# Attention and two dense blocks on one core: the transposition of a head's remainder columns as the first job of the next head's first slot, instead of the last job of its own head's last slot

**Trace summary.** The page is one execution under the profiler, slowest core; times in us unless marked ns, Lnnn a source line. Parts: engine busy times, 40 slices in busy tenths (PEclk is TensorE's granted clock), DMA queues, the critical chain, the costliest instruction groups (busy, mean ns, idle before and its releaser), DMA issues.

```text
span 1105.7 us, 22500 instructions
## 1 busy us (share of the span) xinstructions
PE 1064.1 (96%) x7680; PEld 1009.5 (91%) x7680; DVE 551.0 (50%) x1478; ACT 529.3 (48%) x1224; POOL 549.9 (50%) x869
## 2 busy tenths in 40 slices
PE   5988899999999999999999899999999999999998
PEld 4887888999999999999999899989899899898997
DVE  6777777768677777677776321332112122121120
ACT  6666667666666666576665432314123132141230
POOL 6566658656657666576575212554133142241431
PEclk9999999999999999999999999999999999999999
DMA  6334321212121212121310400500100001001000
GB/s 187 86 85 114 83 68 39 56 50 56 34 72 29 62 44 57 44 62 29 77 29 23 169 17 24 194 11 30 39 9 28 26 12 38 9 28 38 9 10 20
DMA packets 84296, 58.00 MB, mean 52 GB/s; under 512 B 63472, under 2 KB 72176, under 8 KB 83696
## 3 DMA queue, kind: packets, MB, share of 16 engines
q1 hardware_dynamic: 84208, 56.88, 18.6%
HBM read 38.27 MB, written 9.44 MB: 43 GB/s over the span
## 4 chain that ended last, share of the span: by engine, by line
PE 87%; DVE 4%; issue 3%; ACT 2%; POOL 2%; DMA 1%; SPq 0%; ACTq 0%; POOLq 0%
PE tr_ps L635 18%; PE acc_ps L555 18%; PE sc_ps L618 17%; PE acc_ps L567 9%; PE acc_ps L540 6%; PE sc_ps L487 6%; PE tr_ps L501 5%; PE acc_ps L587 4%; PE acc_ps L516 2%; DVE prob L863 1%; DVE neg_max L849 1%; PE acc_ps L525 1%; PE acc_ps L542 1%; DVE w3t_lo L910 1%; POOL x_lo L1035 1%
## 5 line engine op out<-in xcount | busy, mean ns | idle before, releaser
L1055 POOL TENSOR_TENSOR g_lo<-gate,g_hi 128x256 fp32r<-128x256 f32 x144 | 107.8, 751 | 244.5 <-ACT g_hi L825 244.4
L989 POOL TENSOR_SCALAR prob<-prob,row_inv,p_add 128x576 f32<-128x576 f32 (+1 forms) x160 | 133.6, 835 | 131.5 <-DVE row_inv L878 131.5
L816 ACT ACTIVATE sig<-sc_ps 128x256 f32<-128x256 f32 x144 | 55.4, 384 | 256.4 <-PE sc_ps L618 256.4
L618 PE MATMUL sc_ps<-u_hi,wi_hi 128*128 128x256 f32 x576 | 162.1, 281 | 1.4 <-DVE gate L960 1.4
L618 PE MATMUL sc_ps<-u_lo,wi_hi 128*128 128x256 f32 x576 | 162.0, 281 | 0.0
L618 PE MATMUL sc_ps<-u_hi,wi_lo 128*128 128x256 f32 x576 | 161.8, 281 | 0.0
L555 PE MATMUL acc_ps<-x_hi,w_hi 128*128 128x288 f32 x512 | 156.1, 305 | 5.5 <-POOL x_lo L1035 3.6
L555 PE MATMUL acc_ps<-x_lo,w_hi 128*128 128x288 f32 x512 | 150.8, 294 | 0.0
L555 PE MATMUL acc_ps<-x_hi,w_lo 128*128 128x288 f32 x512 | 150.7, 294 | 0.0
L863 DVE SCALAR_TENSOR_TENSOR prob<-sc_ps,thresh,prob 128x576 f32<-128x576 f32 (+1 forms) x160 | 129.4, 809 | 19.8 <-ACT prob L662 19.7
L960 DVE TENSOR_TENSOR gate<-sc_ps,sig 128x256 f32<-128x256 f32 x144 | 61.0, 424 | 142.3 <-ACT sig L816 142.2
(11 more groups left out here) (105 smaller groups left out, 2571.1 us busy)
## 6 DMA issues: line engine op xcount, KB each, us to landing
k_st<-k_st SPq DMA_DIRECT2D x62, 144.0 KB, 2.5
u_dram<-u_sb SPq DMA_DIRECT2D x32, 144.0 KB, 1.8
u_raw<-u_dram SPq DMA_DIRECT2D x9, 512.0 KB, 3.8
out_dram<-o_sb SPq DMA_DIRECT2D x18, 256.0 KB, 2.0
qk_nat<-in_q_dram SPq DMA_DIRECT2D x32, 128.0 KB, 2.2
qk_nat<-in_k_dram SPq DMA_DIRECT2D x32, 128.0 KB, 2.4
v_raw<-in_v_dram SPq DMA_DIRECT2D x32, 128.0 KB, 2.2
w_row<-in_moe_w_dram SPq DMA_DIRECT2D x8, 512.0 KB, 4.1
```

Of the source, the lines that this page charges most:

```text
L618: last = nc.tensor.matmul(sc_ps[:, m // 2 % 2, m % 2, 0:CH], w[:, m * P:(m + 1) * P], x[:, kt, :], start=(kt == 0 and n == 0), stop=(kt == ...
L989: nc.gpsimd.tensor_scalar(p, p, row_inv[0:m, s % 2:s % 2 + 1], p_add[0:m, :], ALU.mult, ALU.add).then_inc(normed, 1)
L1055: nc.gpsimd.tensor_tensor(g_lo[:, m, :], gate[:, m % 2, :], g_hi[:, m, :].bitcast(F32), ALU.subtract).then_inc(g_lo_made, 1)
```

**Old kernel.**

- time, median of three runs: 1106.94 us (1106.05 to 1108.08)
- profiled execution: its own time, its span: 1107.83 us, 1105.7 us
- TensorE matmul busy: 1064.1 us (96%)
- VectorE, ScalarE, GpSimd busy: 551.0, 529.3, 549.9 us
- chain that ended last, TensorE's share: 87%

**Task.**

```python
def _attn_ref(q, k, v, tau):                      # 4 batches, 8 heads, 576 rows, head size 64
    scores = (1 / 8) * np.matmul(q, k.transpose(0, 1, 3, 2))
    thresh = np.max(scores, axis=-1, keepdims=True) - tau
    scores = np.where(scores >= thresh, scores, -1e9)
    scores = scores - np.max(scores, axis=-1, keepdims=True)
    attn = np.exp(scores)
    attn = attn / (np.sum(attn, axis=-1, keepdims=True) + 1e-09)
    return np.matmul(attn, v)

x = attn_out as (2304 tokens, 512)
x = ((x @ w1) * (x @ w2)) @ w3 @ w_out            # widths 1024, 1024, 1024, 512
h = x @ w_in                                      # width 2048
out = (h * (1 / (1 + np.exp(-h)))) @ w_out2       # width 512
```

**Modification.** The same "rem" job with the same copy is put elsewhere in the list. It was the last job of slot t = 4 of its head, after that slot's dense jobs and ahead of the scores. Now it is the first job of slot t = 0 of the next head, after the transpositions of tile s-2 and ahead of the job "q" of the head after. Its place in the turn of the two banks, and in ScalarE's order, moves with it, since both are made from the same lists.

```diff
@@ plan_window
             h, t = divmod(s, NT)
             if s == -FIRST:
                 plan[s] += [("q", 0), ("k", 0), ("qk", 0)]
+            if t == 0 and s > 0:
+                plan[s] += [("rem", h - 1)]
             if t == 0 and (b < B - 1 or h + 1 < H):
                 plan[s] += [("q", h + 1)]
             if t == 1 and s > 0 and (b < B - 1 or h + 1 < H):
@@
             if t == 1 and len(plan[s]) > 2:
                 plan[s][1], plan[s][2] = plan[s][2], plan[s][1]
-            if t == FULL and s > 0:
-                plan[s] += [("rem", h)]
```

**Predicted.** TensorE was taken to bound windows 1 to 3. Some 0.6 us of wait per head over 23 heads made 14 us, window 0 counted 0 and later phases were unchanged: 1121 us, range 1111 to 1129.

**After the run.** The kernel now needs 1.4% more time.

The changed kernel takes 1122.86 us (median of four runs, 1122.16 to 1123.43) against 1106.95 us for the kernel before (median of four): 15.9 us more, ratio 1.0143 with a 95% interval of 1.0125 to 1.016. The profiled execution has a time of its own of 1123.01 us and a span of 1120.9 us, against 1105.7.

The account below looks back on a forecast made before the run.

Parts of the forecast that it names:

- TensorE sets the time in windows 1 to 3, so a new wait is lost in full: Windows 1 to 3: TensorE is busy 137.33 of 138 us, so any new wait there adds its whole length.
- A wait of some 0.6 us per head: Slot 0: TensorE reaches the dense job after 1.23 us, but rem's bank is free only at about 1.85 us.
- 0.07 for the signal between engines: Slot 0: estimated signal delay, moving the bank's release from 1.78 to about 1.85 us after the first transpositions start.
- The 0.1 us that the prediction allowed for a product's copy ahead of them: Slot 0: ScalarE's copy of the product before may add 0.1 us to the wait for rem's bank.
- 23 heads: Windows 1 to 3: 23 of the 24 heads have the wait, a few lacking a dense job in slot 0; 14 us together.
- Window 0 comes out even: Window 0: rem's 3.1 us of waits in five places go, about the same returns behind q; put at 0 us.
- The strongest way to no loss: Slot 0: ScalarE, without rem's copy in slot 4, frees the bank in time; 1104 us; faster by over 0.2% had 0.07.

**Why the prediction was right.**

The main cause, as forecast: the kernel became 15.9 us slower because TensorE, which has no idle time to spare in windows 1 to 3 (the batches whose attention is interleaved with dense jobs), now waits once per head for ScalarE to read out a PSUM bank. The jobs take two banks in turn. The remainder's transposition ("rem") and the transposition of the next head's queries ("q") now stand side by side, and the job behind them wants the first one's bank back. Without a wait it would start 0.79 us after the remainder's start (0.44 for it, 0.35 for q). The bank is free only after 1.33 us: 0.60 until the four transpositions are done, 0.09 until ScalarE's copy begins, 0.59 for the copy, and 0.05 until TensorE starts. The difference is 0.54 us: the dense job used to start 0.35 us after q and now starts 0.89 after it, in all 22 places, 11.9 us together. Seven more such waits stand in window 0 and make 3.5 us, so the one cause accounts for some 15.4 of the 15.9 us.

With the same job still first in the same slot of windows 1 to 3 but a dense job between it and q, the kernel took 1107.89 us against 1107.71 before: the whole loss of these windows was gone (the interval reaches from 0.3 us less to 1.8 more). With q put first and the remainder second it took 1119.82 us, and the wait was for the copy of q.

The Trainium skill, Perfetto Trace Analysis, section "Matmuls", says that independent matmul groups should rotate through different PSUM banks so that the readout of one overlaps the matmuls of the next. The traces agree, and show its limit: with two banks the readout hides behind a dense job of about 1.6 us, and does not hide behind the transpositions of q, which hold TensorE for 0.35 us.

Point by point:

- *TensorE sets the time in windows 1 to 3, so a new wait is lost in full.* Right. 22 waits of 0.54 us make 11.9 us, and the two runs with the loss split between the windows measured 12.1 us (q first, then the remainder, window 0 untouched) and 3.9 us (the change in window 0 alone), together 16.0 against 15.9 for the whole change. The fit to 0.1 us is luck: the intervals reach from 9.7 to 13.5 us and from 2.9 to 6.0.
- *A wait of some 0.6 us per head.* It was 0.54. The sum let the copy of the ordinary transpositions (pt_hi) and the remainder's copy follow the end of the first transpositions at full length, 0.60 + 0.59 + 0.59, and added 0.07 for the signal between engines, which none of its rows shows. The traces show the remainder's copy starting 0.49 us after pt_hi's and not 0.59, and TensorE starting 0.05 us after the copy's end. So the bank is taken again 1.76 us after the start of the first transpositions, and not after 1.85. The order of the two copies hardly matters: the remainder's own transpositions end only 0.09 us before its copy begins, and with its copy put first the wait fell by 0.05 us. The 0.1 us that the prediction allowed for a product's copy ahead of them didn't show in any of the 22 places (0.88 to 0.90).
- *23 heads.* The plan has 22 with q and a dense job together; the last two heads have no q behind the remainder, and their dense job starts 0.35 us after it, without a wait. Together with the size of the wait, 14 us was forecast here where 11.9 came.
- *Window 0 comes out even: the remainder's waits of 3.1 us go, and as much comes back behind q.* This was the mis-sized term: it was put at 0, and the change in window 0 alone cost 3.9 us. The waits of 3.1 us did go, but they had been no loss that could be won back: the scores behind them waited for VectorE's mask anyway, and counted from the head's product with v they start at 9.22 us before the change and at 9.23 after. Q, too, starts at 11.39 us both times. What came back behind q was the same wait for the remainder's bank as in the other windows, here of the product w3 @ w_out: 0.2 or 0.7 us per head (0.55 in the first), since ScalarE is in some heads still busy with a copy of weights. With 3.0 us in six heads it is nearly all of the 3.1 us that they lost, 0.52 each. When ScalarE copied the remainder first, 0.4 of the 0.52 went.
- *The strongest way to no loss: ScalarE, rid of the remainder's copy in a head's last slot, runs early enough.* It didn't. The copy can't start before the transpositions are done, however idle ScalarE is, and these moved with it.

The predicted 1121 us lies 1.9 us from the measured 1122.86 partly because two errors had opposite signs, 2 us too much in windows 1 to 3 and 4 us too little in window 0. One remark on the profiled spans: they differ by 15.2 us, while the start of the last product with v differs by 16.7 (633.94 against 617.24), since the stage from there on took 488.5 us before and 487.0 after. In the experiments' profiles it took 488.3 to 491.6, though nothing in it was changed. A single profile is therefore worth no more than a few us in its total, and the account above is by starts inside the windows and by medians.

**What to carry to other kernels.**

When jobs take N buffers in turn, add up a producer and the N-1 jobs behind it, from start to start, and compare with the time from the producer's start until it is done, plus the time until the readout begins, plus readout and signal. Here N was 2, 0.79 us stood against 1.33, and a long job between the two short ones made the wait go; whether a third bank would do the same wasn't tried. Two short jobs side by side can fail that test even if each of them stood well between long ones.

Before a wait is counted as a gain to be had, ask what the engine would wait for next. Here 3.1 us of waits went and not one later start came earlier, because the mask held the scores anyway. Starts counted from a fixed point in each head show at which job time is lost; sums of waits don't: the largest new sum in window 0, 6.7 us for the mask, cost nothing, and the 1.7 us for the remainder's copy stood for a loss of 3.0.

**What was not expected.**

- The idle time that the profile shows before a matmul understates the loss: 0.29 us shown where the start moved by 0.54, since the four transpositions before it are drawn with 0.60 us although the next matmul had started 0.35 us after theirs before the change. The row of the weight load at the same place (345.32) shows 0.53.
- ScalarE's copies of 128x512 from PSUM, shown with 0.58 or 0.59 us, start 0.48 to 0.50 us apart when nothing holds them (344.19 and 344.68; 342.72 and 343.20).
